# Attention, expert routing and a gated MLP on one core: keys of the first head pair copied on chip, two TensorE operations placed elsewhere

## The diff under test

Group 0's keys come in two halves of 384 positions, and `k_win` is no longer loaded. GpSimd copies group 0's ranges from `k_sb`: tile 0 first, then, after both halves and the summaries, tiles 1 and 3, 2 and 4, and 5. VectorE reduces the two halves apart. The product of zeros stands behind the scores of unit 1, and its zeros are written after the key maxima. In the last step of each group `turn_vsum` stands behind `turn_probs`; in step 2 it keeps its place.

```diff
+def copies_before(g):
+    return 6 * g + 2 if g else 0
...
         def load_first_keys(sp):
-            load_keys(sp, 0)
-            windows = k_win[0].rearrange("p (t c) -> p t c", t=QT)
-            for tiles, landed in ((slice(0, FIRST), in_first), (slice(FIRST, QT), in_rest)):
-                sp.dma_start(kwin[0][0:D, tiles, 0:KEYS], windows[0:D, tiles]).then_inc(landed, 16)
-                sp.dma_start(kwin[0][D:P, tiles, TAIL1:SCOLS], windows[D:P, tiles]).then_inc(landed, 16)
+            for i, cols in enumerate((slice(0, S // 2), slice(S // 2, S))):
+                sp.dma_start(k_sb[:, 0, cols], kT[0][:, cols]).then_inc(in_half[i], 16)
...
+            def copy_first(h, count, first, second=None):
+                rows, col = slice(h * D, h * D + D), (0, TAIL1)[h]
+                begin = window_start(first)
+                if second is None:
+                    pool.tensor_copy(kwin[0][rows, first, col:col + KEYS],
+                                     k_sb[rows, 0, begin:begin + KEYS]).then_inc(kwin_copied, 1)
+                else:
+                    step = window_start(second) - begin
+                    src = shared[rows, 2 * S + begin:2 * S + begin + 2 * step]
+                    pool.tensor_copy(kwin[0][rows, first:second + 1:second - first, col:col + KEYS],
+                                     src.rearrange("p (t c) -> p t c", t=2)[:, :, 0:KEYS]).then_inc(kwin_copied, 1)
+                pool.wait_ge(kwin_copied, count)
...
+            pool.wait_ge(zeroed, 3)
+            pool.wait_ge(in_half[0], 16)
+            copy_first(0, 1, 0)
+            copy_first(1, 2, 0)
+            pool.wait_ge(in_half[1], 16)
             key_summaries(0)
+            copy_first(0, 3, 1, 3)
+            copy_first(1, 4, 1, 3)
+            copy_first(0, 5, 2, 4)
+            copy_first(1, 6, 2, 4)
+            copy_first(0, 7, 5)
+            copy_first(1, 8, 5)
...
                 if u == 0:
-                    pe.wait_ge(in_first, 48)
+                    pe.wait_ge(in_first, 16)
                 if u == FIRST:
-                    pe.wait_ge(in_rest, 48)
+                    pe.wait_ge(in_rest, 16)
+                if g == 0:
+                    pe.wait_ge(kwin_copied, (2, 4, 6, 6, 6, 8)[t])
...
                 if u < UNITS:
                     scores(u)
+                if u == 1:
+                    pe.wait_ge(logits_zeroed, 1)
+                    pe.matmul(logitsT, gate_zero[:, 0:P], gate_zero, start=True, stop=False)
                 if u == 2:
                     pe.wait_ge(in_const, 16)
                     turn_vsum(0)
+                if 0 <= u - 2 < UNITS:
+                    turn_probs(u - 2)
                 if u % QT == QT - 1 and u // QT + 1 < GROUPS:
                     turn_vsum(u // QT + 1)
-                if 0 <= u - 2 < UNITS:
-                    turn_probs(u - 2)
...
-            pe.wait_ge(logits_zeroed, 1)
-            pe.matmul(logitsT, gate_zero[:, 0:P], gate_zero, start=True, stop=False)
             pe.wait_ge(zeroed, 3)
...
+            half = NBLK // 2
+            for i in range(2):
+                dve.wait_ge(in_half[i], 16)
+                last = dve.tensor_reduce(kmax[:, 0, i * half:(i + 1) * half],
+                                         k_sb[:, 0, i * S // 2:(i + 1) * S // 2].rearrange("p (n k) -> p n k", k=BLOCK),
+                                         AX.X, ALU.max)
+            last.then_inc(kmax_ready, 1)
             dve.memset(gate_zero, 0.0).then_inc(logits_zeroed, 1)
-            key_max(0, 0)
```

More of the change, by code:

```diff
@@ L305, in build @@
         in_k = [sem(f"in_k{i}") for i in range(2)]
+        in_half = [sem(f"in_half{i}") for i in range(2)]
         in_first = sem("in_first")
@@ L428, in load_keys @@
                 sp.wait_ge(kmax_ready, g - 1)
-            if g >= 3:
-                sp.wait_ge(kwin_copied, 6 * (g - 2))
+                sp.wait_ge(kwin_copied, copies_before(g - 1))
             sp.dma_start(k_sb[:, g % 2, :], kT[g]).then_inc(in_k[g % 2], 16)
@@ L500, in over_query_tiles @@
                 return ap.rearrange("p (o c) -> p o c", o=1).broadcast_to([rows, QT, width])
+            def copy_first(h, count, first, second=None):
[10 more added lines that the diff above has]
+                pool.wait_ge(kwin_copied, count)
             def key_windows(g):
-                pool.wait_ge(in_k[g % 2], 16 * (g // 2 + 1))
+                pool.wait_ge(in_k[g % 2], 16 * ((g + 1) // 2))
                 if g >= 2:
@@ L514, in key_windows @@
                                          src.rearrange("p (t c) -> p t c", t=2)[:, :, 0:KEYS]).then_inc(kwin_copied, 1)
-                    pool.wait_ge(kwin_copied, 6 * (g - 1) + 3 * h + 3)
+                    pool.wait_ge(kwin_copied, copies_before(g) + 3 * h + 3)
             def key_summaries(g):
@@ L820, in scores @@
                 if u == 0:
-                    pe.wait_ge(in_first, 48)
+                    pe.wait_ge(in_first, 16)
                 if u == FIRST:
-                    pe.wait_ge(in_rest, 48)
+                    pe.wait_ge(in_rest, 16)
+                if g == 0:
+                    pe.wait_ge(kwin_copied, (2, 4, 6, 6, 6, 8)[t])
                 if t == 0 and g:
                     pe.wait_ge(in_q[b], 16 * ((g + 1) // 2))
-                    pe.wait_ge(kwin_copied, 6 * g)
+                    pe.wait_ge(kwin_copied, copies_before(g + 1))
                 if t == 0:
@@ L1195, in key_max @@
                 b = g % 2
-                dve.wait_ge(in_k[b], 16 * (g // 2 + 1) + 16 * it)
+                dve.wait_ge(in_k[b], 16 * ((g + 1) // 2) + 16 * it)
                 if g >= 2:
```

## The computation

```python
k_sum = k.reshape(B, H, nb, 32, D).max(axis=3)        # nb = 24 blocks
v_sum = v.reshape(B, H, nb, 32, D).mean(axis=3)
scores_l = scale * q @ k.T                            # kept where |pos_q - pos_k| < 16
scores_s = scale * einsum(q, k_sum) + log(32)
a = softmax(concat([masked scores_l, scores_s]))      # over both parts together
attn = a @ concat([v, v_sum])
x = tokens x 512 of attn
...                                                   # top expert per token with capacity 192, 8 experts
...                                                   # x @ w_in, softmax gate, layer norm, @ w_out
```

## Baseline

| what | value |
|---|---|
| time, median of 3 runs | 503.63 us |
| lowest and highest | 503.1 and 507.51 us |
| the profiled execution: time, span | 507.52 us, 505.7 us |
| TensorE busy | 475.6 us (94%) |
| VectorE busy | 341.0 us (67%) |
| ScalarE busy | 169.1 us (33%) |
| GpSimd busy | 132.0 us (26%) |
| DMA, 0 to 12 us | 94% busy, 248 GB/s |
| DMA, 12 to 25 us | 96% busy, 351 GB/s |
| granted TensorE clock, mean | 0.982 |

### One profiled run, no edit

How to read it: one execution, slowest core, us unless ns; L and a number is a source line. 1 busy time by engine, 2 the same in 40 slices (tenths; PEclk the granted TensorE clock), 3 DMA queues, 4 the chain that set the end, 5 groups by cost and what they waited for, 6 DMA issues and landing times.

```text
span 505.7 us, 8426 instructions
## 1 busy us (share of the span) xinstructions
PE 475.6 (94%) x2877; PEld 411.7 (81%) x2877; DVE 341.0 (67%) x1170; ACT 169.1 (33%) x436; POOL 132.0 (26%) x193
## 2 busy tenths in 40 slices
PE   5999999989799889999999999999999999999992
PEld 2777777778679879878998988899897899899871
DVE  5677777659879798799869787986975630400440
ACT  2677777940021021234224113411411331230340
POOL 3685666710040120032121112122102322010011
PEclk9999999999889889999999999999999999999998
DMA  9977765210073261027045044115404619000001
GB/s 249 347 228 228 238 227 151 64 33 0 1 237 128 75 229 62 1 92 294 22 174 191 22 164 181 42 40 187 161 21 167 218 32 354 0 23 0 1 21 41
DMA packets 25608, 62.52 MB, mean 124 GB/s; under 512 B 6624, under 2 KB 14176, under 8 KB 21472
## 3 DMA queue, kind: packets, MB, share of 16 engines
q0 software_dynamic: 6592, 39.85, 21.4%
q1 hardware_dynamic: 18112, 21.13, 13.0%
q10 hardware_dynamic: 864, 1.02, 0.8%
HBM read 55.70 MB, written 6.29 MB: 123 GB/s over the span
## 4 chain that ended last, share of the span: by engine, by line
PE 74%; DVE 15%; issue 5%; ACT 2%; DMA 2%; SPq 1%; POOL 0%; DVEq 0%; ACTq 0%; POOLq 0%
PE psum L1012 15%; PE psum L1029 13%; DVE key_wide L1344 6%; PE psum L1094 5%; PE psum L1101 5%; PE psum L1095 4%; PE psum L1063 4%; PE psum L1064 4%; PE psum L1073 4%; PE psum L832 4%; PE psum L861 2%; PE psum L841 2%; PE psum L1041 2%; PE psum L961 2%; DVE keys L1228 2%
## 5 line engine op out<-in xcount | busy, mean ns | idle before, releaser
L1344 DVE TENSOR_SCALAR_CACHE_REDUCE key_wide<-keys,thr 128x1536 bf16<-128x1536 f32 x49 | 88.7, 1809 | 1.1
L1029 PE MATMUL psum<-xs,w_sb 128*128 128x192 f32 x512 | 88.6, 332 | 0.0
L1012 PE MATMUL psum<-shared,w_sb 128*128 128x192 f32 x512 | 86.3, 330 | 1.0 <-ACT shared L730 1.0
L1012 PEld LDWEIGHTS psum<-shared,w_sb 128*128 128x128 f32 x512 | 85.1, 193 | 1.7 <-issue 1.3
L1029 PEld LDWEIGHTS psum<-xs,w_sb 128*128 128x128 f32 x512 | 84.7, 193 | 0.0
L609 POOL DMA_INDIRECT w_sb<-w,widx x32 | 31.3, 979 | 108.7 <-DVE widx L1419 66.6
L633 POOL TENSOR_TENSOR gain<-spread,cst 128x1 f32<-128x1 f32 x12 | 6.8, 568 | 164.3 <-DVE spread L1479 164.3
L1228 DVE CUSTOM_DVE_ANT_0 keys<-psum,w_sb 128x184 f32<-128x184 f32 x96 | 29.7, 347 | 25.6 <-PE psum L832 18.3
L832 PE MATMUL psum<-w_sb,shared 128*128 128x376 f32 x96 | 43.7, 541 | 1.3 <-DMA w_sb<-k_win 1.3
L692 ACT ACTIVATE keys<-keys,nmax 128x184 f32<-128x184 f32 x96 | 42.0, 439 | 5.2 <-DVE nmax L1228 5.2
L1446 DVE TENSOR_TENSOR yT_lo<-psum,yT_hi 128x384 fp32r<-128x384 f32 x16 | 8.8, 555 | 51.7 <-ACT yT_hi L730 51.5
(11 more groups left out here) (158 smaller groups left out, 830.8 us busy)
## 6 DMA issues: line engine op xcount, KB each, us to landing
shared<-kT SPq DMA_DIRECT2D x8, 384.0 KB, 5.6
shared<-vT SPq DMA_DIRECT2D x8, 384.0 KB, 6.4
shared<-v_main SPq DMA_DIRECT2D x8, 384.0 KB, 3.1
x_rows<-xs SPq DMA_DIRECT2D x8, 384.0 KB, 5.0
shared<-qT SPq DMA_DIRECT2D x7, 384.0 KB, 4.7
w_sb<-w_in SPq DMA_DIRECT2D x4, 512.0 KB, 5.4
w_sb<-w_out SPq DMA_DIRECT2D x8, 256.0 KB, 5.1
shared<-v_tail SPq DMA_DIRECT2D x16, 48.0 KB, 3.6
```

Source lines behind the costliest of these rows:

```text
L1012: mm = pe.matmul(turn[u % 2][:, i * CAP:(i + 1) * CAP], w1_sb[:, par, first:first + P], xT[:, c, :], start=(c == 0), stop=(c == KC - 1))
L1029: mm = pe.matmul(turn[u % 2][:, (d % 2) * CAP:(d % 2 + 1) * CAP], w2_sb[:, par, first:first + P], hT[:, c, :], start=(c == 0), stop=(c == ...
L1344: link(dve.tensor_scalar(hits, keys[:, :], cand, -float(CAP), ALU.is_ge, ALU.add, accum_out=count[:, :]))
```

## Timing with the edit

Run time stayed within half a per cent, down by 0.39%.

The kernel after took 502.64 us (median of 20 runs, 500.84 to 504.74), the kernel before 504.19 us (20 runs beside them, 501.95 to 507.61). The ratio is 0.9961 with a 95% interval of 0.9944 to 0.9978: about 2.0 us less, between 1.1 and 2.8 us. (The two medians alone are 1.55 us apart, which is inside that interval.)

The account below looks back on a forecast made before the run. The opening was taken as bound by the order in which loads land, the loop by a chain alternating between TensorE back to back and VectorE. 503.6 - 1.0 (opening) - 1.6 (loop) = 501.0 us, between 499.0 and 503.5.

Parts of the forecast that it names:

- 1.6 us for the groups: Loop: the turn of the value sums no longer holds up the probabilities; 1.6 us of TensorE's waiting counted as won.
- 1.0 us for the opening: Opening: the wait behind the scores of unit 2 ends near 11 us instead of 11.6 us, plus shorter products; 1.0 us counted.
- TensorE's 1.9 us of waiting in 7 groups: Loop: TensorE's wait for the normalised tile in the kernel before; the chain runs through it, 1.6 us counted as won.
- the landing of the value sums' input: Opening: without 491,520 bytes of prepared ranges, 2.0 us of DMA time, it lands near 8.5 us instead of about 10.5 us.
- bring the first scores forward by 0.4 us: Opening: the reduction by halves starts the first scores, at 6.18 us before, perhaps 0.4 us earlier.
- The copies of tiles 1 and 3: Opening: GpSimd's two copies, 0.43 us each, end about 6.3 us, before unit 1 needs them.
- 1.65 us in the way of unit 2: Opening: the product of zeros now stands between units 1 and 2, ending near 10.3 us; unit 2's scores come no earlier.
- a little more: Opening: TensorE without gaps runs its next products sooner at the short duration; no separate size, inside the 1.0 us.

Follow-up runs that it names:

- the second series: The kernel after, unchanged, run and profiled again in another chip session: ratio to before 0.9953 (0.9929 to 0.9977).

## Looking back

### Why the prediction was right, and where its terms were right by luck

Three marks in the profiles are used here. TensorE turns the value sums once for each of the eight groups: the second turn ends the opening, from it to the eighth are six groups, and routing begins when VectorE reduces the logits.

The forecast was 501.0 us, within 499.0 to 503.5, and 2.6 us less than before. Measured were 502.64 us and 2.0 us less (ratio 0.9961, 0.9944 to 0.9978), and the interval of 1.1 to 2.8 us holds the forecast gain. Its two terms were 1.6 us for the groups and 1.0 us for the opening.

**The main cause is the place of the turn of the value sums in each group.** With that edit alone in the kernel before, the time fell by the same part as with the whole change (ratio 0.9957, interval 0.9935 to 0.9979), and the six groups from the second to the eighth turn took 69.49 us in place of 71.16 us. With the whole change except this edit they took 70.95 us, and the time could not be told from before (0.9988, interval 0.9966 to 1.0009). Over all profiles, four with the old order took 70.95 to 71.16 us, ten with the new order 69.40 to 69.49 us: 1.6 us, the size that was forecast from TensorE's 1.9 us of waiting in 7 groups.

**The way there was another than the forecast had.** It said that the chain of waits that ends last runs through TensorE's wait for the normalised tile, and so gets shorter by that wait. What the order does is let the turn of the probabilities start 0.5 us earlier; ScalarE's copy and the next exponentials follow 0.53 us earlier, and the next masking on VectorE, which waited 0.46 us for those exponentials, starts 0.28 us earlier. Only this is kept (the times of one group, counted from the same reduction of value sums). That the sizes agree, 0.22 us of waiting and 0.25 to 0.28 us a group, is partly luck. That TensorE is not the only limit of the loop was shown by doing the turn twice in the kernel after: with one more record in each group the six groups took 69.46 us, the same as with one.

**The opening was counted at 1.0 us by the landing of the value sums' input.** The times do not resolve it: with the turn's edit alone, so without the new opening, the ratio was 0.9957, against 0.9961 with both. In the profiles the second turn lay at 18.96, 18.83 and 18.09 us in three profiles with the opening of before (mean 18.63 us), and at 17.80, 17.43, 18.55 and 18.52 us in four with that of after (mean 18.08 us). That is 0.55 us, and each group of profiles spreads by more, 0.87 and 1.12 us (one of the four has one more short product in its opening). The term was about twice as big as what the marks show, and its steps need mending:

- The input landed earlier, as forecast: its reduction began at 10.15 and 9.75 us in place of 10.49 and 10.54 us, and then because VectorE was busy. In a kernel that takes the sums a unit earlier it began at 8.63 us without a wait, so the forecast of about 8.5 us for the landing was good; the kernel after does not use it. With the removed transfers put back it waited until 11.42 us.
- The halves were to bring the first scores forward by 0.4 us. They held them back: the second half was reduced from 4.62 us at the earliest, where one whole transfer was there by 4.02 us, and the first scores started at 5.91 us with the whole transfer (one profile), at 6.14 to 6.92 us with halves.
- The copies of tiles 1 and 3 were to end at about 6.3 us. They began at 6.46 us and took 0.50 us each where 0.43 us was forecast, so by these numbers they ended near 7.45 us, still before TensorE came to unit 1 at about 8.0 us (half of 2.84 us behind 6.55 us).
- The product of zeros was seen as 1.65 us in the way of unit 2. It was not: the scores of unit 2 waited for the rest of the queries, until 10.48 us, and the product filled that gap. With the product put first again in the kernel after, the gap and the long durations came back and the second turn was at 18.86 us, as before; with the product behind unit 1 and nothing else changed in the kernel before, it was at 17.72 us, as after. These are single profiles, but the next paragraph shows by which part of the opening they differ. The forecast had this only as "a little more" from short durations that begin sooner.

What acts there is the duration of TensorE's own records. Up to the values of unit 0 the two openings took the same, 14.3 us in the mean; from there to the second turn the first profile of before took 4.67 us and that of after 3.79 us. Over all fourteen profiles this stretch was 4.43 to 4.67 us where long durations lasted past 15 us, and 3.72 to 3.90 us elsewhere. The scores of a single unit took 1.46 to 1.62 us while the durations were long and 0.80 to 0.90 us later. Those of the first two units back to back took 2.84 us against 1.43 us, and this factor is that of TensorE's two clock levels, 1.2 and 2.4 GHz, although the row of granted clock reads 1.00 for the first 25 us in every profile.

In the three profiles with a gap of 0.70 to 1.14 us ahead of the scores of unit 2 while the durations were still long, these lasted past 15 us. In the other eleven, where the product or late first scores left no gap there or one of at most 0.35 us, or where short durations had come by 7.1 us, they ended by 12.5 us. That the gap is what tells them apart is only read from these profiles: no run varied the gap alone. In one of the eleven, the kernel with the first sums taken earlier, TensorE too had a gap of 0.61 us at that time, ahead of the turn of the sums, and its long durations ended by 11.2 us.

The Trainium skill, "TensorE: Matmul & The Clock Gate", Part 1, says that an engine that has been busy gets the full clock, and that the number of slow matmuls at the start differs between runs of one kernel; the traces agree with both. In the kernel before, which had a gap, the short durations began at 16.6 and 16.4 us in its two profiles, and with the product in the gap at 9.8 us; in a kernel with the same opening as before and another order in the loop they began at 12.0 us. How the moment is chosen no run here shows.

**Where the rest went.** Routing began 2.74 us earlier in one pair of profiles and 3.00 us in the other (109.80 and 106.80 us), and the times say 2.0 us (1.1 to 2.8) and, in the second series, 0.9953 (0.9929 to 0.9977), 2.4 us with an interval of 1.2 to 3.6 us. Each interval holds the mark of its pair. Behind the start of routing no steady loss shows: its length swung between 391.6 and 396.0 us over the fourteen profiles, old and new order alike, and went with the granted clock there, for instance 392.1 us where that was 0.98 from 110 to 200 us and 395.7 us where it was 0.92. What sets that clock was not tested. This swing is larger than the whole gain, and is why the spans of two profiles must not be compared.

### What to carry to other kernels

Where an engine waits in its queue for something that only later work needs, put the work that is ready ahead of it, and price the move by following it to the next engine that waited for that work, not by the wait alone. Before you call an engine the limit because the chain runs through it without a gap, give it a little more work and see whether the period grows. A product that is needed anyway can be put into a gap of TensorE near the start: here the stretch behind it was 0.5 to 0.9 us shorter where the long durations ended early, though the times did not resolve it. And where the path needs the last part of a load, look at when that part lands before you split the load: here the split made it later.

### What the runs showed that was not expected

- One transfer of 393,216 bytes was usable by 4.02 us (one profile); as two of 196,608 bytes, issued one behind the other, the second was usable only at 4.62 to 5.39 us (nine profiles), while the reduction of the first began at 3.47 to 3.80 us.
- The chain of waits had TensorE without a gap over a stretch of six groups in which a further product of 0.11 us a group cost nothing.
- The mean granted clock of the stretch from 110 to 200 us read 0.92 to 0.99 over fourteen profiles, 0.92 and 0.96 for the kernel before and 0.98 and 0.94 for the kernel after, and the part from routing to the end was up to 4.4 us longer in the profiles with the lower readings.
- GpSimd's copies of the ranges took 0.35 us for 64 x 160 elements and 0.50 us for 64 x 320 (0.69 us for two, 1.98 us for four), where the later copies of 64 x 320 took 0.43 us (2.55 us for six): half the size does not halve the copy.
